# Attention heads ahead of a two-layer MLP: a later turn of phi, a new order of small copies, and an accumulator that is no longer cleared

### Which function is being tuned?

```python
scores = scale * q @ k.T;  scores = where(causal, -1e9, scores)
a = softmax(scores)                                   # divisor + 1e-9
local = a @ v
q_p = phi(q)                                          # where(q > 0, q, exp(q) - 1) + 1
mem_out = (q_p @ M_prev) / (q_p @ z_prev + 1e-6)
x = sigmoid(beta) * mem_out + (1 - sigmoid(beta)) * local
x = (sigmoid(x @ w_gate) * (x @ w_val)) @ w_out       # 512 -> 1536 -> 512
h = x @ w_in;  out = (h * clip(h + 3, 0, 6) / 6) @ w_out2   # 512 -> 2048 -> 512
```

### What was edited?

In the second half of each pair of `lead`, TensorE turns the first four tiles of phi behind the whole product with v instead of in the middle of it; ACT copies them out behind exponential tile 2 and x_high. In the last half of `lead` ACT and DVE copy the turned tiles of phi and of head tile 0 (and phi's last tile) ahead of x's parts, and DVE copies head tile 1 ahead of mask tile 4. DVE takes the row scales ahead of the scaling of phi, and for the first pair mask tile 1 of the second head one half earlier. The first quarter of each batch is peeled out of its loop and copies its product into Y instead of adding it, and GpSimd clears Y no more. The first weight blocks are cut one half of a pair later, and the first loads of weights, v and memory are issued behind later loads of q and k. The diff is cut to the changed lines with one line about them.

```diff
@@ -184,7 +184,7 @@
         ld_qk, ld_v, ld_phi, ld_m, ld_beta = [sem(x) for x in ("ld_qk", "ld_v", "ld_phi", "ld_m", "ld_beta")]
-        init, y_zero, m_zero = sem("init"), sem("y_zero"), sem("m_zero")
+        init, m_zero = sem("init"), sem("m_zero")
         g_e, g_1, g_r, gates = sem("g_e"), sem("g_1"), sem("g_r"), sem("gates")
@@ -259,7 +259,7 @@
         def first_block(n, p):
-            k = 2 * n + p - 1
+            k = 2 * n + p - 2
             return k if 0 <= k < GV else None
@@ -268,7 +268,6 @@
-        ZERO_Y = ((3, 1), (4, 0), (4, 1), (4, 1))
@@ -291,17 +290,20 @@
             with eng.Fori(0, whole) as b:
-                with eng.Fori(0, QPB - 1) as q:
+                pair(b * QPB + LAG, b * QPB, b, 0)
+                with eng.Fori(1, QPB - 1) as q:
                     pair(b * QPB + q + LAG, b * QPB + q, b, q)
             r = n_pairs - LAG
-            with eng.Fori(0, r - 1 - whole * QPB) as q:
+            pair(whole * QPB + LAG, whole * QPB, whole, 0)
+            with eng.Fori(1, r - 1 - whole * QPB) as q:
                 pair(q + (whole * QPB + LAG), q + whole * QPB, whole, q)
             both(n_pairs, True, (True, False), False, r, whole, QPB - 1, cut=B - 1)
-            with eng.Fori(0, QPB - 1) as q:
+            quarter(n_pairs - QPB, 0)
+            with eng.Fori(1, QPB - 1) as q:
                 quarter(q + (n_pairs - QPB), q)
@@ -409,6 +411,13 @@
                 load_qk(u + 2)
+                if u == 0:
+                    for j in two:
+                        load_m_first(0, j)
+                    load_tiles(v_first[0], v_n, 0, ld_v_first[0])
+                if u == 1:
+                    for k in range(NST):
+                        stage_block(0, 0, k)
                 if p == 0 and n == FIRST:
@@ -434,12 +443,6 @@
             load_phi(0)
-            stage_block(0, 0, 0)
-            load_tiles(v_first[0], v_n, 0, ld_v_first[0])
-            for j in two:
-                load_m_first(0, j)
-            for k in range(1, NST):
-                stage_block(0, 0, k)
             walk(sp, lead, step)
@@ -547,9 +550,6 @@
                     cut_v(n, 0)
-                for x, at in enumerate(ZERO_Y):
-                    if (n, p) == at:
-                        pool.memset(Y[:, :, x * S:(x + 1) * S], 0.0).then_inc(y_zero, 1)
@@ -788,10 +788,10 @@
                     v_tiles(1)
-                    turn_phi(n, 0, None)
                     scores(n, p, 3)
                     v_tiles(3, 4)
+                    turn_phi(n, 0, None)
                     turned_tile(0)
@@ -1008,10 +1008,10 @@
                     cut_q(n + 1, 0)
-                    move_phi(n, 0)
                     exp_tile(n, p, 2)
                         x_high(n - 1, 1)
+                    move_phi(n, 0)
                     move_tile(n, 0, 0)
@@ -1023,11 +1023,11 @@
                     cut_q(n + 1, 0)
+                    exp_tile(n, p, 2)
                     move_hi(n, p, "phi", 0, None)
-                    exp_tile(n, p, 2)
-                    x_high(n - 1, 1)
                     move_hi(n, p, "head", 0, None)
                     move_hi(n, p, "phi", 1, None)
+                    x_high(n - 1, 1)
                     exp_tile(n, p, 3)
@@ -1258,11 +1258,14 @@
                     mask_tile(n, 1, 0)
+                    if n == 0:
+                        mask_tile(n, 1, 1)
                     phi_scales(n)
                 elif n < FIRST:
-                    mask_tile(n, p, 1)
+                    if n >= 1:
+                        mask_tile(n, p, 1)
+                    row_scales(n, p)
                     phi_scaled(n)
-                    row_scales(n, p)
                     mask_tile(n, p, 2)
@@ -1273,17 +1276,17 @@
                     mask_tile(n, p, 1)
+                    row_scales(n, p)
                     phi_scaled(n)
-                    row_scales(n, p)
                     mask_tile(n, p, 2)
                     move_lo(n, p, "phi", 0, None)
-                    x_rest(n - 1, 1)
                     move_lo(n, p, "head", 0, None)
                     move_lo(n, p, "phi", 1, None)
+                    x_rest(n - 1, 1)
+                    move_lo(n, p, "head", 1, None)
                     mask_tile(n, p, 4)
-                    move_lo(n, p, "head", 1, None)
                     low_m(n)
@@ -1339,13 +1342,14 @@
                             j = int(unit[1])
-                            if j == 0:
-                                dve.wait_ge(y_zero, B)
                             y = Y[:, j // 2, bass.ds(b * S + (j % 2) * HALF, HALF)]
                                 dve.wait_ge(f_y, OU * r + j + 1)
-                            dve.tensor_tensor(y, ps[:, out_bank(j, alone), 0:HALF], y, ALU.add).then_inc(f_y, 1)
+                            if isinstance(q, int) and q == 0:
+                                dve.tensor_copy(y, ps[:, out_bank(j, alone), 0:HALF]).then_inc(f_y, 1)
+                            else:
+                                dve.tensor_tensor(y, ps[:, out_bank(j, alone), 0:HALF], y, ALU.add).then_inc(f_y, 1)
                             if j >= OU - 2:
```

### Where does the old version spend its time?

One profiled execution on the slowest core, in us unless ns is written; L12 is line 12 of the kernel. 1 busy time (PEld: TensorE's weight loads), 2 busy tenths in 40 slices (PEclk: granted clock), 3 DMA queues, 4 the chain that ended last, 5 costly groups with the idle time before them and its releaser, 6 DMA issues.

```text
span 1139.1 us, 21924 instructions
## 1 busy us (share of the span) xinstructions
PE 1099.2 (96%) x6928; PEld 1020.8 (90%) x6928; DVE 587.2 (52%) x1313; ACT 560.2 (49%) x1259; POOL 498.6 (44%) x517
## 2 busy tenths in 40 slices
PE   5998999998999998999999999899999999999998
PEld 3667999998999998999999999898999999899996
DVE  4888766765767766767744333643223232332321
ACT  4776676675776675775754333222323232232322
POOL 5889567565657656656543445992000000000000
PEclk9999999999999999999999999899999999999999
DMA  7541533432442432343222223440000000000000
GB/s 179 131 124 45 131 101 89 108 101 60 115 114 76 121 109 59 103 117 84 73 65 66 83 83 93 124 119 17 28 0 28 0 28 0 0 28 0 28 0 28
DMA packets 100194, 81.36 MB, mean 71 GB/s; under 512 B 7728, under 2 KB 85552, under 8 KB 100144
## 3 DMA queue, kind: packets, MB, share of 16 engines
q1 hardware_dynamic: 100144, 80.77, 26.3%
HBM read 76.03 MB, written 4.72 MB: 71 GB/s over the span
## 4 chain that ended last, share of the span: by engine, by line
PE 85%; DVE 4%; issue 3%; ACT 2%; POOL 2%; DMA 1%; DVEq 0%; SPq 0%; ACTq 0%; POOLq 0%
PE ps L595 81%; PE ps L636 3%; PE ps L650 1%; POOL prob L522 1%; DMA stage<-w_gate 1%; DVE prob L1209 1%; DVE phi L1191 0%; DMA stage<-w_val 0%; POOL WO L509 0%; ACT pt_hi L913 0%; DVE znorm_e L1181 0%; DVE Y L1348 0%; DVE znorm L1179 0%; ACT prob L956 0%; DVE q_s L1125 0%
## 5 line engine op out<-in xcount | busy, mean ns | idle before, releaser
L595 PE MATMUL ps<-x_hi,WG 128*128 128x288 f32 x1536 | 325.5, 298 | 3.9 <-DVE pt_lo L1157 2.7
L595 PEld LDWEIGHTS ps<-x_hi,WG 128*128 128x128 f32 x1536 | 252.5, 189 | 6.7 <-DVE pt_lo L1157 3.4
L595 PE MATMUL ps<-x_lo,WG 128*128 128x288 f32 x768 | 226.8, 295 | 0.0
L595 PE MATMUL ps<-c_hi,W 128*128 128x384 f32 x768 | 213.3, 340 | 3.3 <-DVE c_lo L1362 3.2
L509 POOL TENSOR_TENSOR WG<-stage,WG 128x512 fp32r<-128x512 f32 x96 | 128.4, 1354 | 120.7 <-ACT WG L941 120.7
L595 PE MATMUL ps<-W,g_hi 128*128 128x512 f32 x576 | 179.0, 391 | 0.0
L595 PE MATMUL ps<-h_hi,WO 128*128 128x288 f32 x768 | 166.2, 299 | 5.6 <-DVE Y L1348 5.6
L1367 DVE SCALAR_TENSOR_TENSOR g_raw<-g_raw,ps 128x384 f32<-128x384 f32 x96 | 53.2, 554 | 217.9 <-ACT g_raw L1101 217.9
L1101 ACT ACTIVATE g_raw<-ps 128x384 f32<-128x384 f32 x96 | 47.3, 492 | 213.2 <-PE ps L595 213.2
L595 PEld LDWEIGHTS ps<-c_hi,W 128*128 128x128 f32 x768 | 142.0, 190 | 8.3 <-DVE c_lo L1362 4.6
L522 POOL TENSOR_SCALAR prob<-prob,rscale 128x128 f32<-128x128 f32 (+4 forms) x160 | 108.7, 697 | 88.6 <-DVE rscale L1169 88.6
(11 more groups left out here) (104 smaller groups left out, 1850.5 us busy)
## 6 DMA issues: line engine op xcount, KB each, us to landing
stage<-w_out SPq DMA_DIRECT2D x64, 256.0 KB, 2.7
qk_st<-qk_t SPq DMA_DIRECT2D x54, 288.0 KB, 4.1
stage<-w_gate SPq DMA_DIRECT2D x48, 256.0 KB, 3.2
stage<-w_val SPq DMA_DIRECT2D x48, 256.0 KB, 3.0
out<-y_out SPq DMA_DIRECT2D x6, 768.0 KB, 3.5
qn_st<-q_n SPq DMA_DIRECT2D x16, 256.0 KB, 3.1
stage<-w_in SPq DMA_DIRECT2D x16, 256.0 KB, 2.7
v_st<-v_n SPq DMA_DIRECT2D x12, 256.0 KB, 2.7
```

Source lines behind the costliest of these rows:

```text
L595: return pe.matmul(o, l, r, start=start, stop=stop, skip_group_check=True)
```

### How long did it take before?

| | before |
|---|---|
| median time | 1143.23 us |
| time of the profiled execution | 1140.96 us |
| its span | 1139.1 us |
| mean granted TensorE clock | 0.993 |
| busy over the span: PE, DVE, ACT, POOL | 96%, 52%, 49%, 44% |
| busy in 40 to 60 us (attention alone): PE, DVE, ACT, POOL | 18.71, 17.90, 15.07, 16.57 us of 20 |
| busy in 80 to 100 us (its last part): PE, DVE, ACT, POOL | 17.07, 18.80, 14.07, 18.05 us of 20 |
| busy in 200 to 600 us (with the first MLP): PE, DVE, ACT, POOL | 391.65, 265.30, 266.68, 241.34 us of 400 |

### What was predicted before the run?

No single engine was taken to limit the first 104 us, where engines wait in turn; TensorE bounds the rest. Gains 5 + 3 + 0.5 = 8.5 us from 1143.2 gave 1134.7, near 1135 us, 8 times in 10 between 1127 and 1144.

### Did it help?

Faster: a run takes 0.53% less time than it did.

The changed kernel takes 1134.53 us (median of 8 runs, 1133.25 to 1136.74). The kernel before, timed beside it, takes 1140.03 us (8 runs). The ratio is 0.9947, with a 95% interval of 0.9929 to 0.9964: 5.5 us less, between 4 and 8. The profiled execution took 1135.22 us with a span of 1133.6 us.

The account below looks back on a forecast made before the run.

Parts of the forecast that it names:

- The wait of 6.8 us for scaled phi is filled, and 5 us of it count.: First 104 us: turning phi behind the product with v fills TensorE's 6.8 us wait; later phi copies leave 5 us.
- A third of the clears' 8.1 us is on the path, with shorter small operations of DVE: 3 us.: Attention: dropping GpSimd's four clears of Y (8.1 us, a third on the path) and shorter small DVE operations gain 3 us.
- The loads and later weight blocks bring perhaps 0.5 us of the start.: Start of the kernel: later weight blocks and earlier loads of q and k gain perhaps 0.5 us.
- TensorE's other wait: At the start: a 2.8 us wait of TensorE, which the prediction described as for scaled probabilities.
- From 104 us on: 0 us.: From 104 us TensorE bounds; 32 additions into Y becoming copies are off the path, peeled loops swap branches for code: 0 us.
- the other side: Peeled bodies fetched fresh stall TensorE and late phi copies delay the memory product: over 20 us, 1155 us; slower by over 1%: 0.07.

### Why was the prediction right, and where its sum was off?

The prediction was 1135 us, and the kernel took 1134.53. It forecast a gain of 8.5 us, and the gain was 5.5 us (ratio 0.9947, 0.9929 to 0.9964): the time was met within 0.5 us by luck, because the kernel before measured 1140.03 us in the runs beside it, not the 1143.23 us that the forecast started from. The three terms of its sum were 5, 3 and 0.5 us, and none of them was met.

**The main cause of the gain** is the attention ahead of the MLP, which ends 4.8 us earlier: the first product of the gate starts at 95.9 us and not 100.7. The largest part of that is the turn of phi behind the product with v. With the turn and its copy put back alone, the kernel took 1136.99 us (ratio to before 0.9989, an interval apart from the changed kernel's) and that product started 3.3 us later.

**"The wait of 6.8 us for scaled phi is filled, and 5 us of it count."** The mechanism was right: the wait fell to 2.6 us, of which 2.5 us are in the first pair, with no product with v to fill it. The size was too large: other short waits of TensorE in that stretch grew from 2.0 to 4.2 us. A mark shows it pair by pair: ACT's copy of x's high part, called x_high, one in each half of a pair from the second pair on. From the second to the fourth of them it took 18.00 us before and 17.36 us after, 0.6 us less. In the next pair the gain is hidden, 17.19 us before and 17.39 after, because the last weight block moved into its second half; from the fifth to the sixth x_high it took 8.11 us before and 8.26 after, and 7.42 us with the loads and blocks put back. Against the changed kernel with an early turn a pair is 1.2 us shorter, as the row scales now stand ahead of phi and an early turn would wait longer. The late turn alone on the kernel before won 1.9 us between the first and the last x_high, but took 1140.03 us against 1139.37 (1.0008, 0.9989 to 1.0027): from 92 to 104 us TensorE's granted clock was 0.72, and the last 12 turns of the attention took 2.82 us in place of 1.60.

**"A third of the clears' 8.1 us is on the path, with shorter small operations of DVE: 3 us."** Right in kind, and by the marks more than twice too large. With the clears put back alone the way from the first to the last x_high took 1.3 us longer, and the time was 1135.97 us, a ratio of 0.9973 (0.9961 to 0.9985) to the kernel before. That is 3.0 us by the ratios with intervals that overlap, so the time doesn't settle the size. The small operation is seen: an addition on 128x5 elements took 1.18 us beside a clear and ended with it, and 0.17 us without.

**"The loads and later weight blocks bring perhaps 0.5 us of the start."** This was the missed step. The forecast named TensorE's wait of 2.8 us for scaled rows, and did not ask what GpSimd had done before: it waited 2.93 us for the third q and k and then cut a weight block of 1.25 us. With loads and blocks as before, the first x_high came 2.55 us later than in the changed kernel; with them as the only change, it came 2.8 us earlier than in the kernel before. Of this 1.6 to 2.0 us are left at the first gate product, as the weight blocks now meet the fourth pair. In time neither run separates: 1135.38 us (0.9962, against 0.9947 for the changed kernel) and 1138.38 us (0.9997). The forecast called the 2.8 us TensorE's other wait; a longer one, 8.3 us for the first k's low part, stood at the start and hardly moved (7.9).

**"From 104 us on: 0 us."** The copies into Y take 457 ns like the additions, and the peeled loops show nothing like the 20 us of stalls that the other side needed. One stall they do have: all five kernels with peeled loops wait 1.85 to 2.18 us at the first product of the second batch, for nothing that the profile shows, and the three without them do not. It replaces waits for DVE of 1.28 and 0.64 us there in the kernel before, so its net cost is small. What did move is TensorE's clock, which the sum did not hold: by the granted clock of the two profiled executions it cost 3.3 us more than before up to 720 us and 1.6 us less behind it.

The parts do not add up exactly. Put back one at a time, the late turn, the loads, the clears and the row scales cost 3.3, 1.6, 1.3 and 0.4 us at the first gate product, 6.6 us, where all together gave 4.8; each comes from one execution, and two kernels with the same start lay 0.75 us apart behind it. From the first to the last x_high the late turn costs 3.8 us to take out and gives 1.9 alone. A part of this is that the row scales ahead of phi make an early turn wait longer. The order of the last half's copies is worth about 0.45 us by the comparison of the kernels that have it (4.0 to 4.1 us from the last x_high to the gate) with those that don't (4.5 us). In time only the late turn's part is beyond the intervals. The peeling was not run alone, and beyond the one wait what it does by itself stays open.

### What carries over to other kernels?

When one engine waits for another at the start, follow the second engine's own list back past the operation that releases the wait: a late load and a piece of unrelated work stood there, and without them the first mark came 2.4 to 2.8 us earlier, where the forecast had 0.5. Move an operation that depends on a long chain behind independent work; here the copy of its result moved with it, and the turn without the copy was not run. And follow a small gain by marks in the trace, part by part, since its size differs with what else is changed (3.8 us when removed, 1.9 when added, over the same stretch) and the clock behind it can hide it in the time.

### What did the runs show of the hardware?

A GpSimd operation can hold an operation of DVE that works in SBUF, even a very small one. Beside the clears that ran from 94.82 to 98.79 us, a DVE addition on 128x5 elements that started at 97.64 us took 1.18 us and ended at 98.82; without the clears it took 0.17 us. Not every such operation is held: beside the same clears two DVE operations on 64x64 elements (m_hl, from 95.33 us) took 0.46 us together, and 0.47 us without them. With the row scales behind phi, beside GpSimd's k_lo, which ended at 53.25 us, the scaling of phi that started at 52.08 us took 1.84 us and ended 0.67 us behind it; alone it took 0.82 us. The Trainium skill, SBUF — State Buffer, section "Who interferes with whom", calls the pair of ports that the two engines share an exclusive lock held for a whole instruction, for a DVE operation in a two-port mode, and for one with two SBUF inputs beside a GpSimd operation that reads SBUF. The scaling of phi has two SBUF inputs and k_lo reads SBUF, and the trace agrees: its late end follows GpSimd's. The pair of 64x64 operations agrees too, as a clear reads nothing. The held addition has one SBUF input, so it fits if it ran in a two-port mode, which no trace shows.

TensorE's granted clock falls to its lower level of 1.2 GHz for short stretches in the MLP and at the attention's end, and the stretches move with its waits. In the changed kernel it waited 1.98 us until 260.0 us and again until 269.94 us, and the window from 256 to 276 us has 0.83 of full clock; the kernel before waited 1.98 us until 264.22 us and has 0.91. The matmuls of 288 columns that follow take 0.44 us at the lower level and 0.29 us at the higher. The Trainium skill, TensorE: Matmul & The Clock Gate, section "What's actually happening", names these two levels and says that the clock follows how busy the engine has been. The trace agrees for the windows shown here: the lower clock comes behind waits of 1 to 2 us. It does not come behind all of them: with the loads and weight blocks as the only change, TensorE waited 1.98 us until 262.30 us, and its clock was 1.00 from 250 to 280 us.
